# A split-precision MoE kernel: one copy put ahead of a leaky step, and the first loads of the down phase put in another order and in front of three stores

**Trace summary.** One profiled execution on the slowest core, in us unless ns is written; L12 is line 12 of the kernel. 1 busy time (PEld: TensorE's weight loads), 2 busy tenths in 40 slices (PEclk: granted clock), 3 DMA queues, 4 the chain that ended last, 5 costly groups with the idle time before them and its releaser, 6 DMA issues.

```text
span 787.1 us, 15523 instructions
## 1 busy us (share of the span) xinstructions
PE 779.9 (99%) x6110; PEld 639.0 (81%) x6110; DVE 587.4 (75%) x934; ACT 471.4 (60%) x741; POOL 65.3 (8%) x156
## 2 busy tenths in 40 slices
PE   8999999999999999999999999999999999999998
PEld 5788888888888888888888888888878888888886
DVE  7988989987897897647653336656699698779775
ACT  4768887778864546455664456556645555445543
POOL 1233233322210000000000000000000000000000
PEclk9999999999999999999999999999999999999999
DMA  8846876775859588377754686546913730562002
GB/s 306 305 159 186 253 207 216 212 201 167 258 152 311 177 347 268 119 242 242 258 202 167 214 282 226 188 161 201 401 67 122 259 128 27 176 239 95 27 1 80
DMA packets 80663, 154.42 MB, mean 196 GB/s; under 512 B 6480, under 2 KB 31184, under 8 KB 80592
## 3 DMA queue, kind: packets, MB, share of 16 engines
q1 hardware_dynamic: 80592, 153.45, 58.4%
HBM read 96.80 MB, written 56.62 MB: 195 GB/s over the span
## 4 chain that ended last, share of the span: by engine, by line
PE 94%; DVE 3%; DMA 1%; issue 1%; ACT 0%; SPq 0%; DVEq 0%; ACTq 0%
PE hid_a L831 24%; PE scores_ps L831 22%; PE hid_b L831 21%; PE attn_ps L831 14%; PE probs_ps L831 7%; PE attn_ps L824 3%; PE scores_ps L796 3%; DMA g_scratch<-g_out 1%; PE probs_ps L808 1%; DVE ring_lo L1354 1%; DVE g_blk L1574 0%; PE hid_b L991 0%; DVE g_blk L1579 0%; DVE unit_max L1372 0%; DVE shifted L1375 0%
## 5 line engine op out<-in xcount | busy, mean ns | idle before, releaser
L1007 ACT ACTIVATE ring_hi<-g_blk 128x512 fp32r<-128x512 f32 x168 | 105.8, 632 | 107.4 <-PE hid_b L831 40.1
L1354 DVE TENSOR_TENSOR ring_lo<-g_blk,ring_hi 128x512 fp32r<-128x512 f32 x168 | 115.8, 690 | 38.0 <-ACT ring_hi L1007 34.8
L1215 ACT ACTIVATE g_out<-g_out 128x512 f32<-128x512 f32 x72 | 45.4, 630 | 69.0 <-DVE g_out L1558 37.1
L831 PE MATMUL scores_ps<-x_op_P_hi,w_hi 128*128 128x512 f32 x144 | 56.1, 390 | 0.0
L831 PE MATMUL scores_ps<-x_op_P_lo,w_hi 128*128 128x512 f32 x144 | 56.0, 389 | 0.0
L831 PE MATMUL scores_ps<-x_op_P_hi,w_lo 128*128 128x512 f32 x144 | 56.0, 389 | 0.0
L831 PE MATMUL hid_b<-ring_hi,w_hi 128*128 128x512 f32 x128 | 50.0, 391 | 0.2 <-DVE ring_lo L1354 0.2
L831 PE MATMUL hid_b<-ring_lo,w_hi 128*128 128x512 f32 x128 | 49.8, 389 | 0.0
L831 PE MATMUL hid_b<-ring_hi,w_lo 128*128 128x512 f32 x128 | 49.8, 389 | 0.0
L1007 ACT ACTIVATE wide_hi<-ln_blk 128x1024 fp32r<-128x1024 f32 x30 | 31.6, 1060 | 20.2 <-PE scores_ps L831 6.9
L1007 ACT ACTIVATE w_hi<-w_raw 128x1792 fp32r<-128x1792 f32 (+2 forms) x24 | 28.8, 1201 | 21.2 <-DVE w_raw L1513 8.1
(11 more groups left out here) (235 smaller groups left out, 2078.9 us busy)
## 6 DMA issues: line engine op xcount, KB each, us to landing
g_scratch<-g_out SPq DMA_DIRECT2D x96, 256.0 KB, 2.8
g_blk<-g_scratch SPq DMA_DIRECT2D x48, 512.0 KB, 7.2
attn_buf<-qk_in SPq DMA_DIRECT2D x32, 440.0 KB, 5.9
attn_buf<-v_in SPq DMA_DIRECT2D x32, 384.0 KB, 3.7
ln_scratch<-lnT SPq DMA_DIRECT2D x24, 512.0 KB, 6.3
ln_blk<-ln_scratch SPq DMA_DIRECT2D x24, 512.0 KB, 7.0
w_raw<-w_in SPq DMA_DIRECT2D x16, 512.0 KB, 4.3
t_raw<-x_scratch SPq DMA_DIRECT2D x24, 256.0 KB, 4.2
```

Source lines behind the costliest of these rows:

```text
L831: mm = pe.matmul(psum, weights[i], data[j], start=first and n == 0, stop=last and n == 2, skip_group_check=goes_on)
L1007: return act.activation(dst, src, ACT.Copy)
L1215: act.activation(x, x, ACT.Prelu, alpha=0.01).then_inc(s_g[q], 1)
L1354: return ve.tensor_tensor(dst, x, hi.bitcast(f32), ALU.subtract)
```

**Timings so far.**

- time, median of 3 runs: 790.3 us (789.7 to 791.8)
- the profiled execution: time, span: 788.91 us, 787.1 us
- TensorE busy: 779.9 us (99% of the span)
- VectorE, ScalarE busy: 587.4 us (75%), 471.4 us (60%)
- granted TensorE clock: 0.999
- one up product or one down slice (six matmuls): 1.36 us
- `g_scratch<-g_out` stores: 96 of 256 KB, 2.8 us to landing (median)
- `g_blk<-g_scratch` loads: 48 of 512 KB, 7.2 us to landing (median)

**Task.**

```python
x = chunked_attention(q, k, v, mem_k, mem_v)          # 3072 tokens x 512
x = moe1(x)                                           # softmax-gated, layer norm, x @ w_out
h = x @ w_in                                          # 512 -> 2048       "up"
g = np.maximum(0.01 * h, h)                           # leaky step
return g @ w_out                                      # 2048 -> 512       "down"
```

**Patch.** In the up phase, ScalarE copies only two of the last four x2 banks before pair 0 and the other two after pair 0's second kept sum; pair 1 waits for six copies instead of eight. In the second pair of the spans 1 and 2 the leaky step of result 22 moves behind the copy of the first sum. In the down phase, blocks 21 and 22 exchange their places in SBUF, span 0 takes its products in the order of the other spans (P6 before all of P3), the sums in VectorE's order follow that, and SyncE's queue is put in another order: at the border the loads come first, and the stores of (23, 11), (22, 21) and (22, 12) behind all of them.

```diff
 def down_steps(b):
-    if b == 0:
-        return (slices("P1") + slices("P2") + slices("P3", 0, 4) + slices("P6") + slices("P3", 4) + slices("P7") +
-                slices("P5") + slices("P4"))
     return [step for p in ("P1", "P2", "P6", "P3", "P7", "P5", "P4") for step in slices(p)]
...
-    g_blk = {q: at(f"g_blk{q}", x * KB, [P, PAIRS2, HALF]) for q, x in ((11, 80), (21, 96), (12, 112), (22, 16))}
+    g_blk = {q: at(f"g_blk{q}", x * KB, [P, PAIRS2, HALF]) for q, x in ((11, 80), (22, 96), (12, 112), (21, 16))}
...
-                    sp.wait_ge(s_up, UP_COUNT[UPS - 1, {11: ("P1", "P2"), 21: ("P6", "P5"), 12: ("P7", "P7"),
-                                                        22: ("P4", "P3")}[q][c // 2]])
+                    sp.wait_ge(s_up, UP_COUNT[UPS - 1, {11: ("P1", "P2"), 22: ("P6", "P5"), 12: ("P7", "P7"),
+                                                        21: ("P4", "P3")}[q][c // 2]])
...
                 store_g(i - 1, 22)
-                store_g(i, 11)
+                if i < UPS - 1:
+                    store_g(i, 11)
...
-                store_g(i - 1, 21)
+                if i < UPS - 1:
+                    store_g(i - 1, 21)
...
                 if i == UPS - 1:
-                    for c in range(4):
-                        load_g(0, 21, c)
-                    load_g(0, 12, 0)
+                    for q in (22, 12):
+                        for c in range(2):
+                            load_g(0, q, c)
                 else:
                     store_g(i - 1, 12)
...
-            load_g(0, 22, 0)
-            load_g(0, 12, 1)
-            load_g(0, 22, 1)
-            store_g(UPS - 2, 12)
-            for c in (2, 3):
-                load_g(0, 22, c)
-            for c in (2, 3):
-                load_g(0, 12, c)
+            for c in range(4):
+                load_g(0, 21, c)
+            for q in (22, 12):
+                for c in (2, 3):
+                    load_g(0, q, c)
+            store_g(UPS - 1, 11)
+            for q in (21, 12):
+                store_g(UPS - 2, q)
             for q in (22, 21, 12):
                 store_g(UPS - 1, q)
...
 -                        pe.wait_ge(s_x2_copy, 2 * KM)
+                        pe.wait_ge(s_x2_copy, KM + KM // 2)
 ...
-                for m in range(KM):
+                for m in range(KM if n == 0 else KM // 2):
                     copy(x2_stage[n][:, m, :], x2_ps[n][m]).then_inc(s_x2_copy, 1)
+
+            def rest_of_stage_x2():
+                for m in range(KM // 2, KM):
+                    copy(x2_stage[1][:, m, :], x2_ps[1][m]).then_inc(s_x2_copy, 1)
...
-                if i >= 1:
+                second = j == 1 and b >= 1
+                if i >= 1 and not second:
                     leak22(i - 1)
                 keep1(i)
+                if second:
+                    leak22(i - 1)
...
                 keep2(i)
+                if i == 0:
+                    rest_of_stage_x2()
...
-                    elif p == "P3" and j == (3 if b else 6):
+                    elif p == "P3" and j == 3:
                         part_of_u2(b, f)
 ...
-                    if p == "P2" and j >= 4:
+                    if p == "P1" and j >= 4:
                         t3(b, j - 4)
-                    elif p == "P3" and j < 4:
-                        t3(b, j + 4)
+                    elif p == "P2" and j < 4:
                         t2(b, j)
+                    elif p == "P2":
+                        t3(b, j)
                     elif p == "P6" and j < 4:
                         t2(b, j + 4)
                     elif p == "P6":
                         t4(b, j - 4)
-                    elif p == "P3":
-                        t4(b, j)
+                    elif p == "P3" and j < 4:
+                        t4(b, j + 4)
...
-                if p == "P6" and j == 3:
+                if b == 0 and p == "P3" and j in (4, 5):
+                    c11(b, j - 4)
+                elif b >= 1 and p == "P6" and j == 3:
                     c11(b, 0)
                     c11(b, 1)
```

More of the change, by code:

```diff
@@ L917, in up @@
                     elif i == 1:
-                        pe.wait_ge(s_x2_copy, 2 * KM)
+                        pe.wait_ge(s_x2_copy, KM + KM // 2)
                     else:
```

**Estimate beforehand.** The prediction took TensorE to bound the kernel, busy 779.9 of 787.1 us. From 790.3 us it took 0.75 (up part) and 0.2 (ring), added 3.9 (border wait), giving 793.2 us, range 790.3 to 794.8.

**Effect.** New time over old: 1.0043, so close to no change.

| | before | after |
|---|---|---|
| time, median of 14 runs | 789.92 us (788.71 to 792.2) | 793.59 us (791.67 to 795.97) |
| ratio, 95% interval | | 1.0043 [1.0034, 1.0053] |
| profiled execution: time, span | 788.91 us, 787.1 us | 794.28 us, 792.5 us |
| mean granted TensorE clock in it | 0.999 | 0.995 |

The profiled execution after the change is one of the longer ones: its span grew by 5.4 us, the median by 3.7 us.

The account below looks back on a forecast made before the run.

Parts of the forecast that it names:

- TensorE bounds the kernel, so waits are paid in full: Whole kernel: TensorE is busy 779.9 of 787.1 us, so only its small waits can be won back; new ones cost fully.
- The up part (two staged copies later, one copy ahead of a leaky step) wins 0.75 us: Up phase, pair 0's P6 and second pairs of spans 1 and 2: three waits go, 0.22 + 0.26 + 0.27 us.
- A wait of 0.2 us for the ring of split slices in the down phase may go too: Down phase: TensorE's wait for the ring may vanish, a gain of 0.2 us.
- The store of pair 22's result 12 lands 5.2 us later, and 3.9 us of that reach TensorE: Border: four more loads delay the store 5.2 us; less 1.25 us of slack, TensorE waits 3.9 us for P2's slice 4.
- The faster queue that was named as the way to the other side: Border: fewer stores among first loads speed the queue, the store lands near TensorE's need, 789.5 us; no separate chance given.
- Nothing is added behind the wait: After the border wait: VectorE needs about 1.2 us per split and sum against TensorE's 1.36, so no further loss or gain.
- The sum: Whole kernel: 790.3 - 0.75 - 0.2 + 3.9 = 793.2 us; chance of slower by over 0.3% 0.61.
- New product order, exchanged blocks, loads in time: Down phase: the loads for the new product order come in time; no cost in the sum.

**Why the prediction was right in direction and total, and where a step missed.**

The main cause is the place of two stores in the DMA queue. ScalarE copies two kept sums of the first down product over the buffers of two results of pair 22, so it must wait until those are stored, and by its program order the splits of the next slices stand behind these copies. The change put the stores behind all sixteen loads of the first span. The second copy began 4.5 us later than before (572.17 against 567.65 us), TensorE waited 3.3 us for the fifth slice of its second product, and during that wait its granted clock fell from 1.00 to 0.50. With these two stores put ahead of the last four loads, and all the rest of the change kept, the kernel took 788.25 us against 790.5 us of the kernel before on the same chip (ratio 0.9978); with the stores moved late alone, and all the rest as before, it took 795.33 us (1.0058). The whole change was at 1.0043.

Step by step:

- *TensorE bounds the kernel, so waits are paid in full.* Right. The time after is the gains and losses of TensorE's own timeline: 6.2 us lost at the border (3.45 of wait and 2.73 of clock), less 0.75 us won in the up part and 0.67 in the down phase. That leaves 4.8 of the 5.4 us by which the profiled span grew. The other 0.6 us were already there at 325 us, ahead of all that was changed; 0.43 of them came at about 181 us, at a pause that the other trace does not have.
- *The up part (two staged copies later, one copy ahead of a leaky step) wins 0.75 us.* Right as far as it can be seen. The three stretches went from 4.30, 1.62 and 1.63 us to 4.08, 1.36 and 1.36 us; alone, the up part took 789.47 us, 0.9983 [0.9970, 0.9997] of the time before.
- *A wait of 0.2 us for the ring of split slices in the down phase may go too.* It did, and it was worth more. The 0.24 us are only the idle time of the engine. From start to start, TensorE lost 0.51 us at this wait and 0.16 just ahead of it, 0.67 in all, and after the change none of it. It went with the new product order and the exchanged blocks: with the up part alone, or with the late stores alone, the wait is still in the trace.
- *The store of pair 22's result 12 lands 5.2 us later, and 3.9 us of that reach TensorE.* The mechanism is right and the size was somewhat off. The second copy moved by 4.5 us rather than 5.2, most likely since the queue ran at 395 to 423 GB/s from 550.5 us on, where before the slices from 550.5 to 555 us had 344, 397 and 302 GB/s. The faster queue that was named as the way to the other side thus came, but it gave some 0.6 us where about 4 were needed. VectorE had the slice ready at 574.02 us against 574.7 forecast, and TensorE waited 3.3 us, or 3.45 us counted from matmul start to matmul start. With two loads fewer ahead of the two stores and all else as changed, the wait was 0.83 us and the kernel took 788.77 us (0.9981).
- *Nothing is added behind the wait.* This step failed. It looked at the ring and at VectorE's pace, which did hold, and not at the clock. TensorE worked at 1.2 GHz after the wait: thirteen matmuls lost 2.73 us in the profiled execution of the change, seven lost 1.44 us in that of the late stores alone, and none was slow after the wait of 0.83 us. The timed launches have a spread that fits. Of the 14 launches with the change, the two with a mean clock of 1.000 had spans of 789.9 and 790.8 us, nine with 0.997 or 0.998 had 791.1 to 792.7 us, and the three with 0.995 or 0.996 had 792.5 to 794.2 us. The mean clock doesn't say where in the kernel it was lost: three of 25 launches of the kernel before had 0.996 to 0.998 too, and in the profiled execution with the two stores put back, which had 0.998, the clock was at half at 14 to 16 us and full at the border. So the place of the loss is shown in the two profiled executions with the long wait, and only likely in the launches.
- *The sum.* The forecast was 3.9 - 0.95 = 2.95 us over 790.3. The measured 3.67 us over 789.92 are about 3.45 of wait less 1.42 won (0.75 and 0.67), and what remains for the clock in the usual launch, 3.67 - 3.45 + 1.42 = 1.64 us. That is an estimate: the interval of the ratio leaves 0.7 to 2.2 for it. The total came out close in part by luck. A wait taken 0.45 us too large and a gain taken 0.47 us too small hid part of a clock loss that was left out.
- *New product order, exchanged blocks, loads in time.* Right: they cost nothing that can be seen. With them in place and the two stores ahead of the last four loads, TensorE had no wait at the border at all. The traces give them the 0.67 us of the ring wait. The times can't confirm it: 0.9978 for all of the change with the stores ahead and 0.9983 for the up part alone have overlapping intervals.

The Trainium skill, page "TensorE: Matmul & The Clock Gate", section "Part 1: The HAM clock gate", describes half rate as the default and activity as what releases it. The trace agrees: the granted clock was 0.50 behind the wait of 3.3 us and 1.00 again from 580 us, after TensorE had worked since 574.06 us. The section "Wait — 56ns, not 53.3ns?" gives 426.7 ns from start to start for a 512-column matmul at 1.2 GHz and 215.7 ns at 2.4 GHz. The slow matmuls here agree (575.08 - 574.65 = 0.43 us). The fast ones take 0.227 us (1.36 us for six), some 5% more than the page's figure; here the measurement decides.

**What to carry to other kernels.**

Before moving a store behind loads, look for who reuses its source buffer, and for what stands behind that user in its engine's program order: in a queue that runs at 405 GB/s, as here, every 512 KB ahead of the store is about 1.3 us, and the slack (1.25 us here) is read from the trace in one subtraction. A buffer chosen for reuse makes an unimportant store urgent. When a change adds a wait of microseconds to a TensorE that never rested, add the price of the clock behind it, in a range, because executions differ; here that was 1.4 and 2.7 us in two profiled ones, on top of 3.3 and 3.1 of wait, and near 0 by the mean clock of two of the 14 launches. And a small wait costs more than its idle time: count it from start to start (0.51 us for 0.24 us of idle time at one wait for the ring here).

**What the runs showed of the hardware that was not expected.**

- The clock fell inside a single wait. The granted clock had been 1.00 at the border, was 0.71 on average over 572 to 574 us and 0.50 from 574 us on. TensorE's last matmul ahead of the wait had started at 570.38 us. With a wait of 0.83 us the clock remained 1.00.
- The price of nearly the same wait varied: thirteen slowed matmuls after 3.30 us in one profiled execution, seven after 3.15 us in another.
- After the change the queue held over 390 GB/s from 550.5 us on instead of 555 us, and the same bytes had landed some 0.6 us earlier. That the fewer stores among the first loads are the reason isn't shown: with the up part alone and the old order of the queue, another execution ran at over 390 GB/s from 552 us on.
